# Four pairs of heads loaded as runs of six tokens, and a new instruction order up to the first down product

## What was changed

For pairs two to five (numbered 1 to 4) a partition takes six consecutive tokens of one head (1536 bytes in a row) in place of six rows of 256 bytes that lie 96 tokens apart. A transposition of 96 x 128 becomes two products with the identity, one for each head, written to the two halves of the partitions. Since a chunk now holds every sixth token, the copies out of PSUM by ACT and DVE write with a stride of six elements, which puts the tokens back in order. The PSUM banks and the orders of all five engines' lists are new from the first score up to the first down product; the first block of layer 1 has its up groups written out, with the first ELU steps between the splits of the weights.

```diff
@@ -82,11 +82,12 @@
 
 
 ALONE, MIXED = "alone", "mixed"
-Q_BANK, K_BANK = (5, 2, 3, 1), (0, 3, 5, 4)
-SCORE_BANKS = ((0, 3, 4, 6), (5, 0, 7, 5), (2, 7, 6, 7))
-TURN_P_BANK = (0, 2, 3, 3)
-TURN_BANKS = (None, (2, 6, 2, 2), (7, 7, 1, 3))
-OUT_BANK = (0, 5, 0, 2)
+RUN_PAIRS = (1, 2, 3, 4)
+Q_BANK, K_BANK = (0, 5, 5, 0), (2, 0, 1, 0)
+SCORE_BANKS = ((7, 5, 7, 1), (4, 4, 2, 6), (3, 4, 3, 0))
+TURN_P_BANK = (5, 0, 6, 0)
+TURN_BANKS = (None, (6, 2, 4, 6), (3, 3, 2, 4))
+OUT_BANK = (4, 6, 2, 0)
...
     q_pairs = q.rearrange("b (u h) (c p) d -> (b u) p c h d", h=2, p=LT)
     k_pairs = k.rearrange("b (u h) (c p) d -> (b u) p c h d", h=2, p=LT)
+    q_runs = q.rearrange("b (u h) (p c) d -> (b u) p h (c d)", h=2, p=LT)
+    k_runs = k.rearrange("b (u h) (p c) d -> (b u) p h (c d)", h=2, p=LT)
...
+        def in_runs(u):
+
+            return isinstance(u, int) and u in RUN_PAIRS
+
+        def by_head(held_in, u):
+
+            return held_in[held(u)].rearrange("p c n -> p (c n)").rearrange("p (h m) -> p h m", h=2)
+
+        def in_order(tokens, u):
+
+            if in_runs(u):
+                return tokens.rearrange("p (n a c) -> p a c n", a=2, c=NLT // 2)
+            return tokens.rearrange("p (a n) -> p a n", a=2)
+
+        def turned(first, u):
+
+            both = psum[:, first:first + 2, 0:HALF]
+            return both.rearrange("p a (c n) -> p a c n", c=NLT // 2) if in_runs(u) else both
+
...
             def load_q(u):
                 for h in range(2):
+                    if in_runs(u):
+                        sp.dma_start(by_head(q_in, u)[:, h, :], q_runs[u][:, h, :]).then_inc(q_loaded[held(u)], 16)
+                        continue
                     sp.dma_start(q_in[held(u)][:, :, HD * h:HD * (h + 1)], q_pairs[u][:, :, h, :]).then_inc(q_loaded[held(u)], 16)
 
             def load_k(u):
                 for h in range(2):
+                    if in_runs(u):
+                        sp.dma_start(by_head(k_in, u)[:, h, :], k_runs[u][:, h, :]).then_inc(k_loaded[held(u)], 16)
+                        continue
                     sp.dma_start(k_in[held(u)][:, :, HD * h:HD * (h + 1)], k_pairs[u][:, :, h, :]).then_inc(k_loaded[held(u)], 16)
 
...
             load_q(1)
             load_k(1)
-            load_q(2)
             load_k(2)
             load_q(3)
+            load_q(2)
+            load_v_pooled(0)
             load_k(3)
-            load_v_pooled(0)
             load_v_rows(0)
             load_v_pooled(1)
             qk_used(0)
             load_k(HALF_PAIRS)
+            load_v_pooled(2)
             sp.dma_start(wa_raw[:], w_in_v[0]).then_inc(wa_loaded, 16)
             load_v_rows(1)
-            load_v_pooled(2)
             load_v_rows(2)
+            load_q(HALF_PAIRS)
             load_v_pooled(3)
             load_v_rows(3)
-            load_q(HALF_PAIRS)
             sp.dma_start(wb_raw[:], w_out_v[0]).then_inc(wb_loaded, 16)
             v_used(0)
-            load_v(HALF_PAIRS)
+            load_v_pooled(HALF_PAIRS)
+            load_v_rows(HALF_PAIRS)
...
+            def turn_runs(held_in, u, first):
+
+                for c in range(NLT):
+                    for h in range(2):
+                        last = nc.tensor.matmul(psum[HD * h:HD * (h + 1), first + c // 3, LT * (c % 3):LT * (c % 3 + 1)],
+                                                   by_head(held_in, u)[:, h, HD * c:HD * (c + 1)], ident[0:LT, 0:LT], start=True, stop=True)
+                return last
+
             def turn_q(u):
 
                 pe.wait_ge(q_loaded[held(u)], 32 * loads(u))
                 first = q_bank(u)
+                if in_runs(u):
+                    turn_runs(q_in, u, first).then_inc(q_turned, 1)
+                    return
                 for c in range(NLT):
...
+            pe.wait_ge(x_lo_ready, 2)
+            turn_attn(3, 1, ALONE)
             open_groups(0, 0, 0, 3)
-            pe.wait_ge(attnT_copied[1], 3)
-            turn_attn(3, 1, ALONE)
-            pe.wait_ge(attnT_p_copied, 8)
+            pe.wait_ge(attnT_copied[2], 4)
             open_groups(0, 0, 0, 0)
-            mix(2, ALONE)
-            turn_attn(3, 2, ALONE)
-            pe.wait_ge(x_lo_ready, 2)
+            pe.wait_ge(attnT_copied[1], 4)
             open_groups(0, 0, 0, 2)
-            open_groups(0, 0, 1, 3)
-            open_groups(0, 0, 0, 1)
-            open_groups(0, 0, 1, 0, 2, 1)
             mix(3, ALONE)
-            pe.wait_ge(x_lo_ready, 3)
-            turn_q(HALF_PAIRS)
-            open_groups(0, 0, 2, 0, 3, 1, 2)
-            open_groups(0, 0, 3, 0, 1, 2, 3)
-
-            mixed_block1(0, HALF_PAIRS)
+            open_groups(0, 0, 1, 1, 3, 0)
+            open_groups(0, 0, 2, 3, 0, 1)
+            open_groups(0, 0, 3, 0)
+            open_groups(0, 0, 1, 2)
+            open_groups(0, 0, 3, 1)
+            open_groups(0, 0, 2, 2)
+            open_groups(0, 0, 3, 2)
+            pe.wait_ge(x_lo_rest, 1)
+            scores_ready(HALF_PAIRS)
+            mixed_scores(HALF_PAIRS)
+            open_groups(0, 0, 3, 3)
+            group1(0, 0, 4)
+            group1(0, 0, 5)
+            group1(0, 0, 6)
+            group1(0, 0, 7)
+
+            mixed_block1(0, HALF_PAIRS, UP1)
...
-                nc.scalar.activation(qT[slot(u)].rearrange("p (a n) -> p a n", a=2), psum[:, first:first + 2, 0:HALF], ACT.Copy,
+                nc.scalar.activation(in_order(qT[slot(u)], u), turned(first, u), ACT.Copy,
                                      scale=HD ** -0.5).then_inc(qT_copied, 1)
...
             split_last_x(0)
-            copy_qT(HALF_PAIRS, MIXED)
+            split_wb(0, 0)
             split_last_x(1)
-            split_wb(0, 0)
             split_wb(0, 1)
+            elu_parts(0, 0)
+            elu_parts(0, 1)
+            elu_hi(0, 0, 0)
+            elu_parts(0, 2)
+            elu_hi(0, 0, 1)
+            elu_parts(0, 3)
+            elu_hi(0, 0, 2)
             split_wb(0, 2)
+            elu_hi(0, 0, 3)
             split_wb(0, 3)
-
...
-                nc.vector.tensor_copy(kT[slot(u)].rearrange("p (a n) -> p a n", a=2), psum[:, first:first + 2, 0:HALF]
+                nc.vector.tensor_copy(in_order(kT[slot(u)], u), turned(first, u)
                                       ).then_inc(kT_copied, 1)
...
+            split_last_x(1)
             take_qTs(HALF_PAIRS)
-            split_last_x(1)
-
```

More of the change, by code:

```diff
@@ L501, in turn_k @@
                 pe.wait_ge(k_loaded[held(u)], 32 * loads(u))
+                if in_runs(u):
+                    turn_runs(k_in, u, k_bank(u)).then_inc(k_turned, 1)
+                    return
                 for c in range(NLT):
@@ L698, in open_groups, with mixed_block1 @@
                         last.then_inc(group_done, 1)
[L700 to L708, removed]
+            def mixed_block1(i, u, first=0):
+                for g in range(first, GROUPS1):
+                    group1(i, 0, g, u if g == 3 else None)
+                    if g == 0:
                         turn_in(u)
@@ L915, in _ @@
             score(0, 1)
+            pe.wait_ge(kTs_ready, 1)
+            score(0, 2)
+            turn_k(1)
             score(0, 0)
             pe.wait_ge(qT_copied, 2)
[L918 to L921, removed]
+            turn_q(2)
+            pe.wait_ge(exp_done[1], 1)
             score(1, 1)
-            turn_q(2)
             turn_k(2)
-            pe.wait_ge(exp_done[2], 1)
-            turn_attn(0, 1, ALONE)
             pe.wait_ge(qT_copied, 3)
@@ L928, in _ @@
             score(1, 0)
-            score(2, 2)
-            pe.wait_ge(exp_done[2], 2)
-            turn_attn(0, 2, ALONE)
[L932 to L937, removed]
+            turn_attn(0, 1, ALONE)
+            pe.wait_ge(kT_copied, 3)
+            turn_q(3)
+            score(2, 1)
+            pe.wait_ge(exp_done[1], 2)
+            score(1, 2)
@@ L938, in _ @@
+            turn_attn(0, 2, ALONE)
             score(2, 0)
             pe.wait_ge(qT_copied, 4)
+            turn_k(3)
             turn_attn(0, 0, ALONE)
-            score(3, 1)
-            turn_attn(1, 0, ALONE)
+            pe.wait_ge(attnT_copied[2], 1)
+            score(2, 2)
+            pe.wait_ge(kT_copied, 4)
+            turn_attn(1, 0, ALONE)
+            pe.wait_ge(attnT_p_copied, 2)
+            score(3, 1)
+            pe.wait_ge(exp_done[1], 3)
+            turn_attn(1, 1, ALONE)
@@ L943, in _ @@
+            mix(0, ALONE)
+            pe.wait_ge(attnT_p_copied, 4)
+            score(3, 2)
             pe.wait_ge(exp_done[2], 3)
+            turn_attn(1, 2, ALONE)
             score(3, 0)
[L945 to L948, removed]
+            pe.wait_ge(exp_done[1], 4)
+            turn_attn(2, 0, ALONE)
+            pe.wait_ge(attnT_copied[2], 2)
             turn_k(HALF_PAIRS)
-            pe.wait_ge(exp_done[0], 4)
@@ L951, in _ @@
[L951 to L958, removed]
+            pe.wait_ge(attnT_p_copied, 6)
+            mix(1, ALONE)
+            open_groups(0, 0, 0, 1)
+            turn_attn(2, 1, ALONE)
```

(163 more changed lines are left out.)

## The computation

```python
# attention, per head
q_d, k_d, v_d = (t.reshape(B, H, S // 4, 4, D).mean(axis=3) for t in (q, k, v))
out_up = np.repeat(sm_attn(q_d, k_d, v_d), 4, axis=2)
mask = np.abs(pos[:, None] - pos[None, :]) < 4
scores = np.where(mask, scale * np.matmul(q, k.transpose(0, 1, 3, 2)), -1e9)
out = out_up + softmax(scores) @ v
# layer 1: x is 1152 x 512, w_in 512 x 2048, w_out 2048 x 512
h = x @ w_in
x = np.where(h > 0.0, h, np.exp(np.minimum(h, 0.0)) - 1.0) @ w_out
# layer 2: four experts, w1 512 x 1024, w2 1024 x 512
out += p[:, e:e + 1] * (np.maximum(x @ w1[e], 0.0) @ w2[e])
```

## The kernel as it stood

| what | value |
|---|---|
| median of 3 runs | 635.3 us (635.28 to 635.51) |
| the profiled execution, its own time | 638.27 us |
| its span in the trace | 636.2 us |
| PE busy | 627.6 us (99%) |
| DVE busy / ACT busy / POOL busy | 349.5 (55%) / 284.8 (45%) / 323.2 us (51%) |
| share of the chain that ended last | PE 92%, the DMA issue queue (SPq) 5%, DMA 1%, ACT 1% |
| DMA packets under 512 B | 31632 of 51635 |

### One profiled run, no edit

How to read it: one execution, slowest core, us unless ns; L and a number is a source line. 1 busy time by engine, 2 the same in 40 slices (tenths; PEclk the granted TensorE clock), 3 DMA queues, 4 the chain that set the end, 5 groups by cost and what they waited for, 6 DMA issues and landing times.

```text
span 636.2 us, 13096 instructions
## 1 busy us (share of the span) xinstructions
PE 627.6 (99%) x4748; PEld 583.3 (92%) x4748; DVE 349.5 (55%) x792; ACT 284.8 (45%) x793; POOL 323.2 (51%) x284
## 2 busy tenths in 40 slices
PE   8989999999999999999999999999999999999998
PEld 6779999999999999999899899899899889989987
DVE  5956555655668777854365265255365355355352
ACT  5977475756668677553152152152152152142120
POOL 3874545444587999998065065064164163170110
PEclk9999999999999999999999999999999999999999
DMA  9992516141332312121022011021011021010012
GB/s 184 196 236 74 145 68 142 66 110 62 90 110 67 130 69 66 67 67 67 1 66 67 0 66 66 0 66 66 0 66 66 0 68 64 1 67 1 0 50 99
DMA packets 51635, 46.10 MB, mean 72 GB/s; under 512 B 31632, under 2 KB 34192, under 8 KB 51600
## 3 DMA queue, kind: packets, MB, share of 16 engines
q1 hardware_dynamic: 50416, 45.34, 25.2%
q10 hardware_dynamic: 1184, 0.30, 0.2%
HBM read 43.27 MB, written 2.36 MB: 72 GB/s over the span
## 4 chain that ended last, share of the span: by engine, by line
PE 92%; SPq 5%; DMA 1%; ACT 1%; issue 0%; DVE 0%
PE psum L640 17%; PE psum L642 17%; PE psum L641 17%; PE psum L722 11%; PE psum L724 11%; PE psum L720 11%; SPq L401 2%; PE psum L791 2%; PE psum L793 2%; PE psum L792 2%; DMA wb_raw<-in_moe_w_out 1%; SPq L388 1%; SPq L384 1%; PE psum L630 0%; PE psum L601 0%; PE psum L623 0%
## 5 line engine op out<-in xcount | busy, mean ns | idle before, releaser
L1840 POOL TENSOR_TENSOR wb_lo<-wb_raw,wb_hi 128x512 fp32r<-128x512 f32 x64 | 82.0, 1294 | 181.8 <-ACT wb_hi L1073 181.8
L1642 DVE SCALAR_TENSOR_TENSOR o_acc<-psum,gate_now,o_acc 128x512 f32<-128x512 f32 (+1 forms) x73 | 54.3, 743 | 125.7 <-PE psum L642 125.4
L642 PE MATMUL psum<-wb_hi,h_lo 128*128 128x512 f32 (+1 forms) x292 | 113.0, 387 | 0.0
L641 PE MATMUL psum<-wb_lo,h_hi 128*128 128x512 f32 (+1 forms) x292 | 113.0, 387 | 0.0
L640 PE MATMUL psum<-wb_hi,h_hi 128*128 128x512 f32 (+1 forms) x292 | 112.7, 386 | 0.0
L1183 ACT ACTIVATE h_hi<-psum 128x320 fp32r<-128x320 f32 (+1 forms) x128 | 52.5, 411 | 86.6 <-PE psum L724 51.8
L1840 POOL TENSOR_TENSOR wa_lo<-wa_raw,wa_hi 128x512 fp32r<-128x512 f32 x60 | 77.4, 1315 | 16.5 <-ACT wa_hi L1114 16.5
L1189 ACT COPY sums<-psum 128x256 f32<-128x256 f32 (+1 forms) x32 | 12.8, 400 | 153.7 <-PE psum L724 153.7
L724 PE MATMUL psum<-x_hi,wa_lo 128*128 128x256 f32 (+2 forms) x228 | 67.4, 296 | 0.0
L722 PE MATMUL psum<-x_lo,wa_hi 128*128 128x256 f32 (+2 forms) x228 | 67.3, 295 | 0.0
L720 PE MATMUL psum<-x_hi,wa_hi 128*128 128x256 f32 (+2 forms) x228 | 67.3, 295 | 0.0
(11 more groups left out here) (202 smaller groups left out, 1668.4 us busy)
## 6 DMA issues: line engine op xcount, KB each, us to landing
wa_raw<-in_moe_w_in SPq DMA_DIRECT2D x8, 1024.0 KB, 5.3
wb_raw<-in_moe_w_out SPq DMA_DIRECT2D x8, 1024.0 KB, 5.0
wa_raw<-in_moe_w SPq DMA_DIRECT2D x8, 1024.0 KB, 5.0
wb_raw<-in_moe_w SPq DMA_DIRECT2D x8, 1024.0 KB, 5.1
out<-o_acc SPq DMA_DIRECT2D x8, 256.0 KB, 2.0
v_win<-in_v SPq DMA_DIRECT2D x20, 80.0 KB, 3.6
q_in<-in_q SPq DMA_DIRECT2D x10, 144.0 KB, 4.4
v_in<-in_v SPq DMA_DIRECT2D x5, 288.0 KB
```

The lines of the kernel that those rows point to most:

```text
L641: nc.tensor.matmul(bank_cols, w_hi(n), x_lo_(n), start=False, stop=False)
L642: last = nc.tensor.matmul(bank_cols, w_lo(n), x_hi_(n), start=False, stop=(n == chunks - 1))
L1642: nc.vector.scalar_tensor_tensor(o_acc[:, m, cols], psum[:, DOWN2_BANKS[(MT * half + m + n) % 2], cols], gate_now[:, m:m + 1], o_acc[:, m, ...
L1840: nc.gpsimd.tensor_tensor(lo[:, c, :], raw[:, c, :], hi[:, c, :].bitcast(F32), ALU.subtract).then_inc(lo_ready, 1)
```

## Expected

The layers' matmuls hold the end after 55 us, so gains at the start should arrive nearly whole: 635.3 - 2.7 (wait) - 1.45 (clock) - 1.0 (earlier inputs) = 630.2 us, between 627.8 and 633.2.

## On the chip

The edit cost 0.67% of the run time.

After the change the kernel takes 640.39 us (median of 4 runs, 638.85 to 641.31) where the kernel before takes 635.36 us. It is slower by 5.0 us, and 7.2 us above the forecast's upper bound of 633.2. The ratio of the means, in which the profiled execution of the kernel before (638.27 us) counts too, is 1.0067, 95% interval 1.0041 to 1.0094.

The account below looks back on a forecast made before the run.

Parts of the forecast that it names:

- had them as free: PE's turns at the start: twelve products of 96 columns at about 0.71 us, against 0.66 us for six transposes.
- reading "x8" as eight products: PE price step: eight products of 144 columns in 0.71 us, 89 ns each, scaled to twelve of 96 columns.
- little slower: Strided copies on DVE and ACT, both without slack from 10 to 15 us: expected little above DVE's 0.74 us.
- The forecast's rival, copies four times as long: DVE's four strided copies add 8.9 us to a full engine, kernel near 640 us; slower was given 0.07.
- The gain that was counted: Hole at the start's end counted as gone: 2.7 us of wait and 1.45 us of clock, together 4.15 us.
- 2.7 us of wait for the first ELU: PE's 2.70 us standstill while w_out lands and ACT splits its four chunks before the first ELU; counted as gone.
- 1.45 us of low clock: Clock averaging 0.71 from 45 to 50 us, behind the hole, costing about 1.45 us; counted as gone.
- The 1 us that the forecast gave to inputs arriving sooner: Loads at the start: q and k, 2.36 MB, in longer runs bring w_out earlier; about 1 us, an estimate.

## Review

### Why the prediction was wrong

**Main cause: the turns by identity products cost twice as much on an engine with no slack.** The forecast had them as free: 0.71 us for twelve products against 0.66 us for six transpositions. They take 1.21 us each, 24 recorded passes of 50 ns, and PE was busy for all of the 5 us from 10 to 15 us. With the turns made of six transpositions again, and all else as after the change, the kernel took 636.98 us and not 640.39: 3.4 of the 5.0 us. The two times are of different comparisons, in which the kernel before took 636.64 and 635.36 us, but the runs lie far apart (636.84 to 637.06, and 638.85 to 641.31). Eight turns are 8 x (1.21 - 0.66) = 4.4 us of PE. With the short turns PE waited 1.7 us for ACT and DVE that it had not waited with the products, and a pause in which PE waits for no semaphore fell from 1.71 to 0.69 us: 4.4 - 1.7 + 1.0 = 3.7 us, an estimate near the 3.4 measured.

**The failed step was reading "x8" as eight products.** The forecast took the price of a product from a row of the kernel before, 0.71 us for x8 of the pooled mix, as eight products of 89 ns. That row is four products in the program (two chunks by two heads): an fp32 product shows up as two passes here, as the twelve of a turn show up as 24. Counted right, a product of 144 columns cost 0.71 / 4 = 178 ns, and twelve of 96 columns come to 12 x 178 x 96 / 144 = 1.42 us. That over-estimates the 1.21 us measured, but it has the sign and the size: an estimated 8 x 0.76 = 6 us of PE. A transposition is recorded as one pass, six for the six of a turn. With the long runs a chunk's columns for the two heads lie apart, and the change turns each head by itself into its half of the partitions. A reason not to do that with transpositions: the Trainium skill, "TensorEngine Tiling (Array Packing)", section "Gotcha 2: Feature Incompatibilities", says that column tiling excludes transpose mode for fp32 input. No run here shows it; a 96 x 64 transposition to half of the partitions was not run.

**The strided copies: right in kind, the expectation too mild.** The forecast had them "little slower". They went from 0.65 to 1.2 us on ACT and from 0.74 to 1.19 us on DVE. Written in order they gave back 636.98 - 636.14 = 0.84 us of the kernel's time beside turns by transposition. Beside the product turns the median fell by 1.0 us, to 639.36, which is within the spread of the runs. The stride made them 1.6 to 1.9 times as long and was not the main cause. The forecast's rival, copies four times as long, came to near 640 us; that the kernel took 640.39 is chance and does not bear it out. The Trainium skill, "SBUF — State Buffer", section "Door 1: The DMA port swizzle", puts full bandwidth for fp32 at no more than four elements of stride, within lines of 16 bytes; a stride of six elements is beyond that, and the longer copies agree.

**The gain that was counted was mostly not there to win.** The forecast took 2.7 us of wait for the first ELU and 1.45 us of low clock out of a median of 635.3 us, but read both in one execution of 638.27 us. A second trace of the same kernel, at 635.42 us, has a wait of 1.69 us and the full clock all along, and its first down product starts at 51.37 us and not at 54.23. (2.70 - 1.69) + 1.45, about 2.5 us of the 4.15 us, were in that execution alone. The 1 us that the forecast gave to inputs arriving sooner leaned on the same execution, in which ACT could split w_out only when its transfer had landed at 41.51 us; in the second trace ACT starts at 40.13 us without waiting for it. A median and a profile that lie 3 us apart were side by side in the page of before, and the sum mixed them.

**What was left of the wait moved.** The new order does close the first groups before the mixed scores, and PE no longer waits at the fifth up group. But ACT's list now has the next pair's pooled and first local exponentials, from 51.96 to 54.33 us, ahead of the fifth ELU, and PE waits 1.53 us for that ELU before the first down product. The same 1.53 to 1.54 us stands in the trace of every kernel here with the new order. So the order exchanged 1.69 us of wait for 1.53 us. With neither product turns nor strided copies the changed kernel took 636.14 us, level with the kernel before in the same comparison (ratio 0.9993, 0.9976 to 1.001). Five of the seven executions of the kernel before in it had a granted clock of 0.997 and the four of the changed kernel 1.000; with 1.000 the kernel before took 634.70 to 636.11 us in another comparison, so at an equal clock the new order is level at best.

**The faster loads were real.** With the new order and the old loads PE waited 2.23 us for the third pair's q, and the kernel took 638.22 us; with the long runs, and turns and copies as in the kernel before, the wait was 0.45 us and the kernel took 636.14. The forecast had about 1 us for inputs that arrive sooner; it is 2.1 us in the new order, 1.1 us of it between executions at the full granted clock (one of them with the old loads), but that order needs it to come out level.

**What stays open.** PE's pause of 1.71 us at no semaphore is part of the trace after, and was 0.69 us with the short turns; it was not taken away by itself, so how much of the 3.4 us went through it is an estimate, 1.0 us. The last section shows what PE waits for there. Of the 5.0 us, 640.39 - 636.14 = 4.25 are shown to be turns and copies; the other 636.14 - 635.36 = 0.8 us is between medians of different comparisons, in which the kernel before itself had 635.3 to 636.6 us, and is not assigned; a pause of 0.98 us at no semaphore, which the kernel before does not have, stands in the trace of the 636.14 us kernel and has that size. With the loads, turns and copies of the change in the old order the kernel took 644.12 us, 8.8 above before; its one execution with a granted clock of 1.000 took 639.48 us, 4.2 above, so about half of the 8.8 us goes with a lower clock, and why the clock fell in three of four executions was not followed up.

### What to carry to other kernels

Count a matmul's price from the program's number of products and not from the "x" of a row: in fp32 one product was two rows here, a transposition one. A cheaper load layout that is paid for in the in-order list of the busiest engine has to be priced there first: 0.55 us a turn, eight times, beat all that the loads gave. Before subtracting a wait seen in a trace from a median, see whether the traced execution is near the median; and when a wait at the head of one list is removed, look for the next one that the same engine will cause, as ACT did here.

### What the runs showed that was not expected

In all the kernels with the new order PE pauses once with no semaphore named, and the place is fixed by a count: after 345 recorded matmuls with product turns, after 342 with transpositions, at different steps of the program. In the old order with product turns PE paused 2.19 us after 344 matmuls and 0.89 us after 220. With the weight loads and the other recorded instructions of TensorE counted in, the pause of 0.89 us stands after the 449th and all the others after the 705th, 256 later.

The traces also show what PE waits for. A queue of its own, marked "instruction", carries packets of 16 KB; from 20 to 23 us of the trace after it has one (packets, MB, share of the engines' time):

```profile
q8 instruction: 1, 0.02, 2.8%
```

This packet starts at 21.47 us and has landed at 22.82. PE has stopped at 22.58 us and goes on at 24.29, 1.47 us behind the landing. In all seven pauses PE goes on 1.3 to 1.6 us after such a packet has landed. In the two traces of the kernel before, the packet had landed at 23.32 and 23.68 us and PE came to its 705th instruction 1.5 us later, at 24.78 and 25.20 us; they have no pause of 0.2 us or more. So PE waits for its next instructions there; no run takes the pause away, and the reading rests on the times agreeing in eight traces.

The pause grew as PE came to that count earlier: 0.40 us at 26.42 us (the new order with the old loads), 0.69 and 0.98 us at 25.50 and 24.75 us (short turns), 1.44 us at 22.90 us (copies in order), 1.71 us at 22.58 us (after). Product turns have 24 recorded matmuls where transpositions have six, so they bring the count forward. The data queue's packets took 108% of the engines' time from 20 to 23 us after; that this makes the instructions late is argued, not shown. The Trainium skill, "Runtime: NRT & Kernel Launch", section "Instruction fetch mechanics", has instructions come by DMA in blocks of 256 and calls the cost of crossing a block mostly hidden; the traces agree with the 256, and here seven crossings cost 0.40 to 2.19 us.

The clock was not the same in all executions of one kernel. In the first trace of the kernel before PE stood still for 2.70 us and the granted clock then averaged 0.71 over 5 us, between the full 2.4 GHz and 1.2 GHz; in the second it stood for 1.69 us and the clock stayed at 1.00. In the trace after PE stood for 1.71 us and the clock was 0.50, the level of 1.2 GHz, from 25 to 28 us, so standstills of one length were followed by either level. With a mean clock of 1.000 the executions of the kernel before in one comparison took 634.70 to 636.11 us, below it 636.89 to 639.19.
